# The last three expert steps: hidden rows turned by TensorE instead of by DMA, and VectorE weighs all first gathered rows

### What does this kernel compute?

```python
def _moe_ref(x, w_gate, w_noise, noise, w1, w2):      # x: 3072 x 512, w1: 8 x 512 x 1024, w2: 8 x 1024 x 512
    noisy_logits = x @ w_gate + np.log1p(np.exp(x @ w_noise)) * noise
    ...                                               # top2, top2_w: softmax over the two best
    for e in range(E):
        for k in range(2):
            mask = top2[:, k] == e
            h = np.maximum(x[mask] @ w1[e], 0.0)
            out[mask] += top2_w[mask, k, None] * (h @ w2[e])

def _moe2_ref(x, w1, w2, w3, w_out):                  # w1, w2, w3: 512 x 768, w_out: 768 x 512
    h = np.maximum(np.maximum(x @ w1, x @ w2), x @ w3)
    return h @ w_out
```

### What was edited?

In steps 52, 53 and 54 the DMA transpose, the two planes and the join go. ScalarE and VectorE write half each of relu(H) as rows of 32 bits (`first_rows`, `second_rows`) into the same buffer; TensorE transposes the eight 128x128 blocks of them into the two banks W_ps after the `down` of two steps earlier (`turn_if_any`), and ScalarE and VectorE take high and low part from there (`hTH_turned`, `hT_low_turned`). A step without a tile does one transpose of the identity with the same waits. The small sums on VectorE that give the counts of stored tiles and the weights of the rows move from after the loop over 50 steps to after its first 16. The first gathered rows were weighed by GpSimd (block 0) and VectorE (blocks 1 to 3); now VectorE does all four, and GpSimd issues the eight gathers in a row. VectorE splits the last weight piece of this part ahead of the weighings rather than between the third and the fourth. TensorE's filler transposes, 28 after the first turned block, become 16 ahead of it, after the low part of step 54.

```diff
--- before.py
+++ after.py
@@ -58,6 +58,7 @@
 K_AT = ({1: (0, 1), 2: (2,), 3: (3,)}, {0: (0,), 1: (1,), 2: (2,), 3: (3,)})
 XG = U // 3
 SURE = TOPK * U // 2 * 2
+FT = T - 3


 def build(nc, qT, kW, vW, wgn, noise, weights, out):
@@ -118,8 +119,8 @@
         wofs_i = sb("wofs_i", [P, T], I32)
         wwait_i = sb("wwait_i", [P, T], I32)
         ntiles_i = sb("ntiles_i", [P, 1], I32)
-        nstored_i = sb("nstored_i", [P, 2], I32)
-        nfirst_i = sb("nfirst_i", [P, 2], I32)
+        stores_i = sb("stores_i", [P, 2, 2], I32)
+        sb("to_row_10", [P, 2], I32)
         wready_i = sb("wready_i", [P, T], I32)
         pieces_i = sb("pieces_i", [P, 3 + T], I32)
         free_i = sb("free_i", [P, NE, EP], I32)
@@ -244,6 +245,8 @@

         O4 = O_ps[:, :, 0:HP * VC].rearrange("p b (h v) -> p b h v", v=VC)
         hp3 = hp[:].rearrange("p (two c) -> p two c", two=2)
+        h_rows = hp[:].bitcast(F32)
+        hT_ps = W_ps[:].rearrange("p two (k c) -> p (two k) c", c=P)
         H_bits = [h[:].bitcast(U16).rearrange("p (c two) -> p two c", two=2) for h in H_ps]
         LG4 = R_ps[:, 0:P]
         LOG = G_ps[:, 0:U * 2 * NE].rearrange("p (u c) -> p c u", c=2 * NE)
@@ -292,9 +295,6 @@
         r_wofs = sem("r_wofs")
         r_done = sem("r_done")
         r_stores = sem("r_stores")
-        wt_ready = sem("wt_ready")
-        ab_weighed = sem("ab_weighed")
-        x2_first = sem("x2_first")
         w_landed = [sem(f"w_landed{i}") for i in range(2)]
         w_first = [sem(f"w_first{i}") for i in range(2)]
         w_more = [sem(f"w_more{i}") for i in range(2)]
@@ -317,6 +317,7 @@
         h_first = sem("h_first")
         h_second = sem("h_second")
         hT_landed = sem("hT_landed")
+        h_turned = sem("h_turned")
         h_joined = sem("h_joined")
         hTH_ready = sem("hTH_ready")
         hTL_ready = sem("hTL_ready")
@@ -435,12 +436,13 @@
             load_first(7)
             transpose_x(2, 1, 0, third=True)
             transpose_h(0, True)
-            with sp.Fori(0, (T - 3) // 2) as i:
+            with sp.Fori(0, (T - 5) // 2) as i:
                 for j in range(2):
                     transpose_x(2 * i + 3 + j, i + 1, 1 - j)
                     transpose_h(2 * i + 1 + j)
-            for t in range(T - 2, T):
-                transpose_h(t)
+            transpose_x(T - 2, (T - 3) // 2, 1)
+            transpose_h(FT - 1)
+            transpose_x(T - 1, (T - 3) // 2, 0)

             for n in range(POOL_CH + 2, NCH):
                 sp.wait_ge(w_split, n - 1)
@@ -572,36 +574,27 @@


             pool.wait_ge(y_filled, 16)
-            pool.wait_ge(r_stores, 4)
-            pool.wait_ge(wt_ready, 1)
-
-            def stored(counts, lowest):
+            pool.wait_ge(r_stores, 1)
+
+            def stored(row, lowest):
                 for j in range(2):
-                    n = pool.value_load(counts[0:1, j:j + 1], min_val=lowest, max_val=16 * (T // 2 + 1))
+                    n = pool.value_load(stores_i[0:1, row, 1 - j:2 - j], min_val=lowest, max_val=16 * (T // 2 + 1))
                     pool.wait_ge(y_stored[j], n)
                     apart()

-            stored(nfirst_i, 16 * (NE // 2 - 1))
+            stored(0, 16 * (NE // 2 - 1))
             def gather_first_rows(u):
                 for k, dst in enumerate((ga_first[u], gb_first[u])):
                     pool.indirect_dma_start(out=dst, out_offset=None, in_=y_dram,
                                             in_offset=bass.IndirectOffsetOnAxis(ap=slot_i[:, k, u:u + 1], axis=0)
                                             ).then_inc((g_landed + g_first)[u], 16)

-            gather_first_rows(0)
-            gather_first_rows(1)
-            a, b = ga_first[0], gb_first[0]
-            pool.wait_ge(g_landed[0], 32)
-            pool.tensor_scalar(b, b, wt[:, 1, 0:1], None, ALU.mult).then_inc(ab_weighed, 1)
-            pool.tensor_scalar(a, a, wt[:, 0, 0:1], None, ALU.mult).then_inc(ab_weighed, 1)
-            pool.wait_ge(ab_weighed, 2)
-            pool.tensor_tensor(a, a, b, ALU.add).then_inc(x2_first, 1)
-            gather_first_rows(2)
-            gather_first_rows(3)
+            for u in range(GT):
+                gather_first_rows(u)
             for j in range(2):
                 pool.wait_ge(xT_landed[j], 16 * ((T + 1 - j) // 2))
             pool.wait_ge(xTL_ready, T)
-            stored(nstored_i, 16 * (NE // 2))
+            stored(1, 16 * (NE // 2))

             def gather2(u, r, j):
                 pool.wait_ge(g_landed[j], 32 * r)
@@ -699,6 +692,19 @@
                 act.wait_ge(hT_landed, 16 * t)
                 act.copy(hp3[:, :, 0:F // 2], H_bits[j][:, :, 0:F // 2]).then_inc(h_first, 1)

+            def first_rows(t, j):
+                act.wait_ge(l1_half, t + 1)
+                if t == FT:
+                    act.wait_ge(hT_landed, 16 * t)
+                else:
+                    act.wait_ge(h_turned, t - FT)
+                act.activation(h_rows[:, 0:F // 2], H_ps[j][:, 0:F // 2], ACT.Relu).then_inc(h_first, 1)
+
+            def hTH_turned(t, j):
+                act.wait_ge(h_turned, t - FT + 1)
+                act.wait_ge(tiles_done, t)
+                act.copy(hTH[j][:], hT_ps).then_inc(hTH_ready, 1)
+
             def y_out(t, r, j, first=False):
                 act.wait_ge(tiles_done, t + 2)
                 if not first:
@@ -773,9 +779,13 @@
             act.wait_ge(y_filled, 16)
             ntiles = act.value_load(ntiles_i[0:1, 0:1], min_val=NE, max_val=T)
             for t in range(SURE, T):
-                if t + 2 < T:
+                if FT <= t + 2 < T:
+                    first_rows(t + 2, t % 2)
+                elif t + 2 < T:
                     first_planes(t + 2, t % 2)
-                if t + 1 < T:
+                if FT <= t + 1 < T:
+                    hTH_turned(t + 1, (t + 1) % 2)
+                elif t + 1 < T:
                     hTH_relu(t + 1, (t + 1) % 2)
                 if t + 3 < T:
                     xTH_copy(t + 3, (t + 1) % 2)
@@ -1042,6 +1052,18 @@
                     dve.wait_ge(hT_landed, 16 * t)
                 dve.tensor_copy(hp3[:, :, F // 2:F], H_bits[j][:, :, F // 2:F]).then_inc(h_second, 1)

+            def second_rows(t, j):
+                dve.wait_ge(l1_done, t + 1)
+                if t == FT:
+                    dve.wait_ge(hT_landed, 16 * t)
+                else:
+                    dve.wait_ge(h_turned, t - FT)
+                dve.tensor_scalar(h_rows[:, F // 2:F], H_ps[j][:, F // 2:F], 0.0, None, ALU.max).then_inc(h_second, 1)
+
+            def hT_low_turned(t, j):
+                dve.wait_ge(hTH_ready, t + 1)
+                dve.tensor_tensor(hTL[j][:], hT_ps, hTH[j][:].bitcast(F32), ALU.subtract).then_inc(hTL_ready, 1)
+
             def h_join(t, first=False):
                 dve.wait_ge(hT_landed, 16 * (t + 1))
                 if not first:
@@ -1071,7 +1093,8 @@
             step(ts(small[:, 3], first_i[:, 1], 0.0, None, ALU.max))
             step(tt(small[:, 4], small[:, 3], tstart, ALU.add))
             step(dve.tensor_reduce(small[:, 5, 0:1], small[:, 4], axis=AX.X, op=ALU.max))
-            with dve.Fori(0, (T - 5) // 2) as i:
+
+            def two_steps(i):
                 for j in range(2):
                     t = 2 * i + j
                     second_planes(t + 2, j)
@@ -1079,33 +1102,38 @@
                     xT_low(t + 3, 1 - j)
                     x_join(t + 4, i + 2, j)
                     h_join(t + 2)
-            for r, (count, to) in enumerate(((small[:, 5, 0:1], nfirst_i), (ntiles_i[:], nstored_i))):
-                for j in range(2):
-                    pair = pairs_i[:, 2 * r + j]
-                    step(ts(pair[:, 0:1], count, float(1 - j), None, ALU.add))
-                    step(ts(pair[:, 1:2], pair[:, 0:1], 1, None, ALU.arith_shift_right))
-                    ts(to[:, j:j + 1], pair[:, 1:2], 4, None, ALU.logical_shift_left).then_inc(r_stores, 1)
+
+            with dve.Fori(0, NE) as i:
+                two_steps(i)
+            step(dve.tensor_copy(small[:, 5, 1:2], small[:, 1, NE - 1:NE]))
+            step(tt(pairs_i[:, 0:2], small[:, 5, 0:2].unsqueeze(2).to_broadcast([P, 2, 2]),
+                    seg[:, 0, 0:2].unsqueeze(1).to_broadcast([P, 2, 2]), ALU.add))
+            step(ts(pairs_i[:, 2:4], pairs_i[:, 0:2], 1, None, ALU.arith_shift_right))
+            ts(stores_i[:], pairs_i[:, 2:4], 4, None, ALU.logical_shift_left).then_inc(r_stores, 1)
             dve.wait_ge(r_a2, 1)
             step(ts(m_s[:, 6], m_s[:, 5], 1.0, 1e-9, ALU.add, ALU.add))
             step(dve.reciprocal(wt[:, 0], m_s[:, 6]))
-            tt(wt[:, 1], wt[:, 0], m_s[:, 5], ALU.mult).then_inc(wt_ready, 1)
+            step(tt(wt[:, 1], wt[:, 0], m_s[:, 5], ALU.mult))
+            with dve.Fori(NE, (T - 5) // 2) as i:
+                two_steps(i)
             for t in range(T - 5, T - 1):
                 if t + 2 < T:
-                    second_planes(t + 2, t % 2)
```

(61 more changed lines are left out.)

### Where does the old version spend its time?

How to read it: one execution, slowest core, us unless ns; L and a number is a source line. 1 busy time by engine, 2 the same in 40 slices (tenths; PEclk the granted TensorE clock), 3 DMA queues, 4 the chain that set the end, 5 groups by cost and what they waited for, 6 DMA issues and landing times.

```text
span 1158.3 us, 22010 instructions
## 1 busy us (share of the span) xinstructions
PE 1114.6 (96%) x6635; PEld 931.1 (80%) x6636; DVE 586.6 (51%) x708; ACT 383.0 (33%) x533; POOL 411.5 (36%) x396
## 2 busy tenths in 40 slices
PE   7996989999999999999999999599999999999998
PEld 6885968888888888888888887588888888888887
DVE  5887866465664755746456474543522314141120
ACT  4776144344342433424434343211111112121111
POOL 5440166446362551643746365322110203010000
PEclk9998899999999999999999999799999999999999
DMA  9889468668577685775768878321111102110001
GB/s 339 280 278 381 137 160 206 170 164 204 157 204 175 155 219 120 195 199 138 191 163 207 179 180 203 93 73 54 55 55 37 55 37 55 55 37 24 13 10 64
DMA packets 217205, 165.72 MB, mean 143 GB/s; under 512 B 178528, under 2 KB 180192, under 8 KB 217120
## 3 DMA queue, kind: packets, MB, share of 16 engines
q1 hardware_dynamic: 191776, 89.45, 29.5%
q0 software_dynamic: 17744, 61.61, 19.7%
q10 hardware_dynamic: 7632, 13.90, 3.3%
HBM read 95.19 MB, written 28.31 MB: 107 GB/s over the span
## 4 chain that ended last, share of the span: by engine, by line
PE 90%; DMA 5%; DVE 2%; issue 1%; ACT 1%; SPq 1%; POOL 0%; DVEq 0%; POOLq 0%; ACTq 0%
PE A_ps L1307 9%; PE A_ps L1309 9%; PE A_ps L1308 9%; PE H_ps L1307 8%; PE H_ps L1309 8%; PE H_ps L1308 8%; PE Y_ps L1307 8%; PE Y_ps L1308 8%; PE Y_ps L1309 8%; DMA hTp<-hp 3%; PE O_ps L1229 2%; PE S_ps L1204 2%; PE X_ps L1309 1%; PE X_ps L1308 1%; PE C_ps L1309 1%; PE C_ps L1308 1%
## 5 line engine op out<-in xcount | busy, mean ns | idle before, releaser
L514 POOL TENSOR_TENSOR wL<-raw,wH 128x1024 f32 (+1 forms) x65 | 168.9, 2598 | 113.9 <-ACT wH L742 105.6
L1307 PE MATMUL A_ps<-x2TH,wH 128*128 128x512 f32 (+1 forms) x456 | 175.5, 385 | 2.9 <-DVE x2TL L1115 2.9
L1049 DVE COPY hc<-hTp 128x2048 uint16<-128x2048 uint16 x55 | 109.0, 1982 | 130.8 <-DMA hTp<-hp 130.8
L1307 PE MATMUL Y_ps<-wH,hTH 128*128 x424 | 166.2, 392 | 7.3 <-issue 5.6
L1308 PE MATMUL A_ps<-x2TL,wH 128*128 128x512 f32 (+1 forms) x456 | 173.2, 380 | 0.0
L1309 PE MATMUL A_ps<-x2TH,wL 128*128 128x512 f32 (+1 forms) x456 | 173.2, 380 | 0.0
L1307 PE MATMUL H_ps<-wH,xTH 128*128 (+1 forms) x424 | 166.5, 393 | 3.7 <-DVE xTL L1037 3.6
L1309 PE MATMUL H_ps<-wH,xTL 128*128 (+1 forms) x424 | 165.7, 391 | 0.0
L1308 PE MATMUL Y_ps<-wL,hTH 128*128 x424 | 165.7, 391 | 0.0
L1309 PE MATMUL Y_ps<-wH,hTL 128*128 x424 | 165.7, 391 | 0.0
L1308 PE MATMUL H_ps<-wL,xTH 128*128 (+1 forms) x424 | 165.6, 391 | 0.0
(11 more groups left out here) (216 smaller groups left out, 1610.6 us busy)
## 6 DMA issues: line engine op xcount, KB each, us to landing
raw<-weights POOLq DMA_DIRECT2D x66, 512.0 KB, 4.5
y_rows<-ys ACTq DMA_DIRECT2D x53, 256.0 KB, 2.4
vS<-vW SPq DMA_DIRECT2D x24, 520.0 KB, 4.3
qs<-qT SPq DMA_DIRECT2D x24, 256.0 KB, 5.3
out<-raw SPq DMA_DIRECT2D x24, 256.0 KB, 2.0
kB<-kW SPq DMA_DIRECT2D x12, 446.0 KB, 5.8
x_rows<-x_front SPq DMA_DIRECT2D x16, 256.0 KB, 7.5
raw<-weights SPq DMA_DIRECT2D x6, 512.0 KB, 6.3
```

The lines of the kernel that those rows point to most:

```text
L514: pool.tensor_tensor(wL[:, bass.ds(at, CH)], src, wH[:, bass.ds(at, CH)].bitcast(F32), ALU.subtract).then_inc(w_split, 1)
L1049: dve.tensor_copy(hc[:].bitcast(U16).rearrange("p k (c two) -> p two k c", two=2), hTp[:].rearrange("p (two k) c -> p two k c", two=2)).th ...
L1307: mm(out_, xH, wH_, start=first, stop=False)
```

### What were the times without the change?

| what | value |
|---|---|
| median of 3 runs | 1159.95 us (1159.42 to 1162.6) |
| profiled execution | 1159.86 us, span 1158.3 us |
| TensorE matmul busy | 1114.6 us (96%) |
| TensorE weight load busy | 931.1 us (80%) |
| VectorE busy | 586.6 us (51%) |
| ScalarE busy | 383.0 us (33%) |
| GpSimd busy | 411.5 us (36%) |
| mean granted TensorE clock | 0.982 of full speed |
| matmul groups Y_ps (one line each) | 424 each, 8 for each tile of a step |

### Did it help?

Change in run time: -0.83%.

| what | before | after |
|---|---|---|
| median | 1159.68 us (1158.78 to 1162.6, 4 runs) | 1150.97 us (1150.21 to 1151.93, 4 runs) |
| ratio after to before | | 0.9917, 95% interval 0.989 to 0.9943 |
| span of the profiled execution | 1158.3 us | 1150.4 us |
| GpSimd busy | 411.5 us | 404.9 us |
| packets of the hardware DMA queue q1 | 191776 | 185536 |

The timeline after, on TensorE, from the end of step 50's product to the last stage (start, us, what, idle time before it in brackets). It answers to the earlier trace rows.

The account below looks back on a forecast made before the run. TensorE was taken to bound the kernel nearly everywhere; the last stage was to start near 737.9 instead of 748.36, 10.5 us earlier, with the same work after, giving 1149.5 us, range 1146 to 1153.

Parts of the forecast that it names:

- TensorE would no longer wait for the low part of step 52: End of expert stage: step 52's product, which waited 5.42 us for hTL, follows step 51's without a wait to about 727.7.
- The eight blocks: TensorE turns eight blocks right after the product ending at 715.1; four take 0.60 us, so 1.2 us.
- at a falling clock: Before the change, step 52's product runs from 726.81 to 734.55, 7.7 us, where the earlier one took about 5.5.
- the empty steps 53 and 54 held VectorE up: Before, these steps keep two more transposes alive, the second 7.70 us; VectorE gets free at 744.4, last stage starts at 748.36.
- The split of the weight piece: On the way to the last stage, the weight piece now split first takes about 0.7 + 1.23 us, to 733.3.
- two weighings and low parts with hand-overs: Before the last stage: two weighings at 1.25 us and two low parts with hand-overs, 4.5 us, to near 737.9.
- the small sums were in the way: End of expert stage: hTL of step 51 is ready by about 713.6, since VectorE's small sums are gone from there.
- The way in which the kernel was to get slower: Moved sums stall a VectorE loop step (5.4 us), turns wait for hTL, gathers are late: 1164 us; slower had chance 0.03.
- The turns were to wait for low parts: Part of the slower case: waits for hTL each hold TensorE by a relu copy and a subtraction, 2.3 us, three times.
- The gathers were to be late: Part of the slower case: late gathers would help eat the gain; otherwise they have from 716 on and should be landed.
- An earlier product: TensorE's product ahead of step 52's, before the change, was said to take about 5.5 us.
- The terms behind step 52's product: From 727.7: last copy, hTH and hTL 3.5 us to 731.2; split to 733.3; weighings and low parts to near 737.9.

### Why was the prediction right?

The prediction was that the last three expert steps, rid of their DMA transposes, would let the last stage begin 10.5 us earlier, and that the kernel would take 1149.5 us. It took 1150.97 us, 0.9917 of the time before, and the stretch in question, from the product of step 50 to the first product of the last stage, went from 38.9 to 28.1 us, 10.8 us less. To the end of the low part of step 54, the last that VectorE owes the expert stage, 13.2 us less were forecast and 13.4 measured; from there to the last stage 2.7 us more were forecast, for VectorE's new work, and 2.6 measured.

**The main cause is the turning of the hidden rows by TensorE in place of the DMA transposes.** Two kernels show it, both with the small sums in the middle of VectorE's loop and with the weighing divided as before: with the DMA transposes the stretch took 37.5 us and the kernel 1158.95 us, with the turning 26.3 us and 1147.84 us. These two differ otherwise in small things: the sums are written in fewer instructions, the first turned block waits for the low part of step 54, and the filler transposes on TensorE are 6 instead of 28. The 28 were not on the way to the last stage: they were over 11.7 us before TensorE had its next work. The new weighing is no part of this gain: in the kernel before, without the turning, it made the stretch 1.8 us longer.

**That TensorE would no longer wait for the low part of step 52 held.** Before, it waited 5.42 us and then ran the product in 7.7 us; after, no wait, and 5.7 us. The eight blocks were turned in 1.03 us, where 1.2 us were forecast. When step 52 alone was given back its DMA transpose, the way from step 50's product to step 52's took 19.9 us instead of 12.3, and the kernel 1155.76 us. The clock went with the wait: behind one of 2.17 us, with only the sums moved in the kernel before, the same product took 5.7 us. Before (us, busy times of the engines, granted clock, DMA share, GB/s):

```profile
721.00:727.00 6.00, 0.58 (x4) 0.33 (x3) 4.04 (x4) 3.06 (x4) 3.59 (x3) 0.77 0.40 143
727.00:731.00 4.00, 4.00 (x10) 3.13 (x11) 0.80 (x2) 0.54 (x1) 3.77 (x3) 0.50 0.71 180
```

After:

```profile
724.00:730.00 6.00, 6.00 (x29) 4.92 (x29) 1.92 (x2) 2.09 (x3) 2.54 (x3) 1.00 0.76 240
```

A granted clock of 0.50 is 1.2 GHz, half of 2.4 GHz. Behind the 5.42 us in which TensorE had next to nothing to do, ten matmuls took 4 us, against 29 in 6 us. The prediction read this product as run "at a falling clock"; the clock had fallen by its start, where matmuls started 0.43 us apart, and it rose within the product, to one matmul every 0.23 us from about 731 us on.

**That the empty steps 53 and 54 held VectorE up held, and it is why the wait alone is worth little.** With the sums moved and nothing else, the wait fell from 5.42 to 2.17 us, the way from step 52's product to the last stage grew from 21.6 to 23.8 us, and the time, 1158.95 us against 1159.94 us before, cannot be told from it. VectorE cannot come to the last stage until the third transpose is in. With all three turned this second way takes 15.8 us, so of the 10.8 us some 5.1 come ahead of step 52's product and 5.7 behind its start. With the DMA transpose left to step 52 alone the whole stretch took 36.3 us, so the two without a tile gave 2.6 of the 10.8 us by themselves. The reverse, with step 52 turned and the other two left, was not run.

**The split of the weight piece, forecast at about 2 us, took 1.96 us, and two weighings and low parts with hand-overs 4.6 us, where 4.5 were forecast.** The prediction took this order as given. It is a loss inside the gain: with the split moved back behind the weighing of block 2 and six filler transposes in place of sixteen, the stretch took 26.7 us instead of 28.1, the first 36 products of the last stage 4.5 us at the full clock instead of 5.9, and the kernel 1148.02 us. The change alone had neither won nor lost in these products, which took 5.8 us before. Giving the weighing of block 0 back to GpSimd as well brought 26.3 us and 1147.84 us, no more. So who weighs block 0 matters by less than half a microsecond; the order and the fillers matter by 1.4 us in the stretch and by 1.4 us more through the clock. Which of those two edits keeps the clock up was not separated, and neither does it by itself: the kernel before with the new weighing, the split first and sixteen fillers ran these products in 4.4 us at the full clock, behind 12.6 us in which TensorE was idle. Its stretch took 40.6 us and the kernel 1160.32 us beside 1158.27 us for the kernel before (ratio 1.0006, 0.9979 to 1.0033).

**That the small sums were in the way was used in the forecast but not priced.** The change with the sums put back behind the loop had the stretch at 29.9 us instead of 28.1. Of these 1.9 us some 0.5 come from the low part of step 51, which ended behind step 50's product, as one of the sums took 2.18 us beside GpSimd's subtraction; the other 1.4 us stand about an idle stretch of TensorE of 1.11 us for which the trace names no cause. The kernel's median was 1150.24 us, so this share is seen in the trace and not in the time.

**The way in which the kernel was to get slower did not come.** The sums in the middle of VectorE's loop were to stall a step: from the table of tokens to step 50's product there were 579.4 us before and 579.1 us after. The turns were to wait for low parts: the first was issued right behind step 50's product. The gathers were to be late: VectorE took up all four weighings without a wait for them. The 1164 us of this way were also more than its prices give: 5.4 us and three times 2.3 us on 1149.5 us make 1161.8, and late gathers had no price.

**Three small readings were off and changed nothing.** An earlier product was put at about 5.5 us and took 5.7, which the forecast then used. The terms behind step 52's product add up to 733.1 and 737.6 us, where 733.3 and 737.9 were written; this makes 10.7 us of gain, nearer still to the 10.8 measured. The eight blocks were priced at twice four blocks, 1.2 us, and took 1.03.

**The difference between 10.8 us in the stretch and 7.9 us between the two profiled spans is not the change's.** The attention part ahead of it ended 3.1 us later in the execution after, at an instruction ahead of all that the change touches, and over the eight kernels profiled that instruction started between 129.5 and 133.3 us. Over the medians the change is worth 8.7 us, and the ratio's interval, 0.989 to 0.9943, is 6.6 to 12.8 us.

### What carries over to other kernels?

In the last steps of a software pipeline there is no other work to hide a long hop, and steps without work still pay it: look there for transfers that a slack engine can replace, and take out all of the chained ones. With one of three left here, 8.2 of the 10.8 us were gone. Compare two traces from an instruction just ahead of the changed stretch rather than by their spans. Whatever else is moved in front of the first dependent work comes off the gain, as the weight split of 1.96 us here, which with ten fillers cost 1.4 us of the stretch.

### What did the hardware show that was not expected?

The DMA transpose of the same 128 x 2048 block of 16 bits stood in the chains with 4.83 to 11.97 us from issue to landing, the two longest (10.28 and 11.97 us) in kernels that issued eight gathers in a row. The runs do not separate the gathers from the loads and stores of that stretch.

A sum of 4 numbers per partition on VectorE, both inputs in SBUF, took 0.164 us in the middle of the loop and 2.18 us beside GpSimd's subtraction, which began 0.81 us earlier (711.12 and 711.93 us) and ended with it (714.09 and 714.11 us). The Trainium skill, page "SBUF — State Buffer", section "Who interferes with whom", says that a VectorE instruction with two SBUF inputs contends with a GpSimd instruction that reads SBUF, and that the shared port pair is an exclusive lock; the trace agrees, with VectorE let go when GpSimd's instruction ended. In the kernel before, the same counts were made by twelve instructions with one input each, and these took 0.14 to 0.15 us each while GpSimd's subtraction ran beside them (709.82 to 712.38 us). Written in fewer instructions, one of them with two inputs, they were cheap only where no such subtraction ran beside them.

TensorE's clock fell in the middle of work: with the change it was granted 0.62 from 734.0 to 738.5 us, 1.00 from 738.5 to 741.0 us and again 0.57 from 741 to 745 us, in which it was busy without a gap. Ahead of that it had idled for 2.56, 0.25 and 1.49 us, with filler and turned blocks between. With the split later and six fillers it was granted 0.63 from 734.0 to 738.5 us and 1.00 from there to 745 us. So a low clock may lie ahead of the products or within them, and the runs do not show what decides it.
